# The low part of an expert tile's second half in two operations, and weight splits moved behind it

## What was changed

It has three parts. `hidden_low` makes the second half's low part in two operations of 256 columns, blocks 4 and 5 and then 6 and 7, each with its own increment of `hg_low`; the first half stays one operation. TensorE's counts become 3t+1, 3t+2 and 3t+3, and a wait stands ahead of blocks 6 and 7 (in tile 0 too). In `tile`, ScalarE's split 3 goes behind `hidden_high(t, 1)`; VectorE's split 2 goes behind `hidden_low(t, 0)` and its split 3 behind `hidden_low(t, 1)`.

```diff
@@ ScalarE, tile @@
                 hidden_high(t, 0)
                 hidden_row(t, 1)
                 gathered_high(t + 1)
-                split(3)
                 hidden_high(t, 1)
-                split(4, 5, 6, 7)
+                split(3, 4, 5, 6, 7)
@@ VectorE @@
             def hidden_low(t, u):
-                part = lambda x: x[:, 4 * u:4 * u + 4].rearrange("p c t -> p (c t)")
                 dve.wait_ge(hg_high, 2 * t + 1 + u)
-                tt(part(hg_l), wide[0][:, u * 512:(u + 1) * 512], part(hg_h).bitcast(F32), ALU.subtract
-                   ).then_inc(hg_low, 1)
+                for c0, c1 in (((4, 6), (6, 8)) if u else ((0, 4),)):
+                    part = lambda x: x[:, c0:c1].rearrange("p c t -> p (c t)")
+                    tt(part(hg_l), wide[0][:, c0 * P:c1 * P], part(hg_h).bitcast(F32), ALU.subtract).then_inc(hg_low, 1)
@@ VectorE, tile @@
-                split(0, 1, 2)
+                split(0, 1)
                 hidden_low(t, 0)
+                split(2)
                 gathered_low(t + 1)
-                split(3)
                 hidden_low(t, 1)
-                split(4, 5, 6, 7)
+                split(3, 4, 5, 6, 7)
                 scaled(t)
@@ TensorE, tile @@
-                    pe.wait_ge(hg_low, 2 * t + 1)
+                    pe.wait_ge(hg_low, 3 * t + 1)
                     down_part(t, o, range(2))
                     turn_h(t, 1)
                     down_part(t, o, range(2, 4))
-                    pe.wait_ge(hg_low, 2 * t + 2)
-                    down_part(t, o, range(4, 8))
+                    pe.wait_ge(hg_low, 3 * t + 2)
+                    down_part(t, o, range(4, 6))
+                    pe.wait_ge(hg_low, 3 * t + 3)
+                    down_part(t, o, range(6, 8))
@@ TensorE, tile 0 @@
                 keep_warm(2)
                 turn_x(1)
+                pe.wait_ge(hg_low, 3)
                 down_part(0, 1, range(6, 8))
```

## The program it belongs to

```python
x = attention(q, k, v, n_global, n_local)        # windowed, 2 x 8 heads, 768 positions, head size 64
x = g(x @ w_in) @ w_out                          # 1536 tokens, 512 -> 2048 -> 512, leaky g
logits = x @ w_gate + modality_bias[modality_id] # 8 experts
e_idx = argmax(logits, axis=1); gate_w = softmax(logits)[e_idx]
for e in range(8):
    mask = e_idx == e
    h = np.maximum(x[mask] @ w1[e], 0.0)         # 512 -> 1024
    out[mask] = gate_w[mask, None] * (h @ w2[e]) # 1024 -> 512
```

## The kernel as it stood

| | |
|---|---|
| median of 3 runs | 606.67 us (605.24 to 608.75) |
| the profiled execution, its own time | 606.72 us |
| its span | 604.9 us |
| TensorE matmuls busy | 585.3 us, 97% |
| VectorE busy | 329.6 us, 54% |
| ScalarE busy | 187.8 us, 31% |
| GpSimd busy | 120.3 us, 20% |
| mean granted TensorE clock | 0.993 |
| stage loads, 32 of 512 KB, issue to landing | 6.1 us |

### Its profile

The page is one execution under the profiler, slowest core; times in us unless marked ns, Lnnn a source line. Parts: engine busy times, 40 slices in busy tenths (PEclk is TensorE's granted clock), DMA queues, the critical chain, the costliest instruction groups (busy, mean ns, idle before and its releaser), DMA issues.

```text
span 604.9 us, 10652 instructions
## 1 busy us (share of the span) xinstructions
PE 585.3 (97%) x3319; PEld 490.0 (81%) x3320; DVE 329.6 (54%) x831; ACT 187.8 (31%) x435; POOL 120.3 (20%) x187
## 2 busy tenths in 40 slices
PE   7999999999999999999999999999999998999995
PEld 4777777888989998899988999887777776777774
DVE  5877788697544455445545566773212388621211
ACT  4888887442010000100000005122211477521121
POOL 4444543997000000000000000001111111211120
PEclk9999999999999999999999999988999999999999
DMA  7965642463010000100001026107311189011110
GB/s 150 205 134 99 136 116 72 140 190 90 1 53 1 0 2 0 52 0 0 0 1 52 1 75 221 43 10 268 116 35 35 52 272 316 23 52 35 35 51 16
DMA packets 74544, 47.63 MB, mean 79 GB/s; under 512 B 52751, under 2 KB 60943, under 8 KB 74512
## 3 DMA queue, kind: packets, MB, share of 16 engines
q1 hardware_dynamic: 70288, 39.50, 23.6%
q0 software_dynamic: 2480, 7.34, 3.6%
q10 hardware_dynamic: 1744, 0.39, 0.3%
HBM read 40.93 MB, written 7.08 MB: 79 GB/s over the span
## 4 chain that ended last, share of the span: by engine, by line
PE 84%; DVE 5%; issue 4%; ACT 2%; SPq 2%; DVEq 1%; DMA 1%; ACTq 0%
PE wide L1241 12%; PE wide L1243 11%; PE wide L1242 11%; PE bank L1241 11%; PE bank L1243 10%; PE bank L1242 10%; PE wide L1229 9%; PE bank L1483 4%; PE wide L1463 2%; PE wide L1339 2%; ACT p_sc L515 1%; PE bank L1475 1%; DVE h_act L864 1%; SPq L377 1%; DVE h_l L867 1%
## 5 line engine op out<-in xcount | busy, mean ns | idle before, releaser
L864 DVE TENSOR_SCALAR h_act<-bank,alpha_sb 128x384 f32<-128x384 f32 x62 | 38.3, 617 | 109.5 <-PE bank L1243 109.5
L1241 PE MATMUL bank<-x_hl,wts 128*128 (+1 forms) x248 | 85.3, 344 | 0.0
L1243 PE MATMUL bank<-x_hl,wts 128*128 (+1 forms) x248 | 83.6, 337 | 0.0
L1242 PE MATMUL bank<-x_hl,wts 128*128 (+1 forms) x248 | 83.3, 336 | 0.0
L1241 PE MATMUL wide<-wts,h_h 128*128 128x512 f32 x192 | 75.7, 394 | 2.3 <-DVE h_l L867 2.3
L1243 PE MATMUL wide<-wts,h_l 128*128 128x512 f32 x192 | 75.9, 395 | 0.0
L1242 PE MATMUL wide<-wts,h_h 128*128 128x512 f32 x192 | 75.7, 394 | 0.0
L1241 PE MATMUL wide<-wts,hg_h 128*128 (+1 forms) x120 | 51.8, 432 | 5.5 <-DVE hg_l L1122 5.0
L1122 DVE TENSOR_TENSOR hg_l<-wide,hg_h 128x512 fp32r<-128x512 f32 x30 | 20.7, 691 | 61.9 <-ACT hg_h L603 61.9
L1241 PE MATMUL bank<-wts,xg_h 128*128 (+1 forms) x120 | 49.6, 413 | 0.3 <-DVE xg_l L1116 0.3
L1241 PEld LDWEIGHTS bank<-x_hl,wts 128*128 128x128 f32 x248 | 46.7, 188 | 1.7
(11 more groups left out here) (211 smaller groups left out, 1027.5 us busy)
## 6 DMA issues: line engine op xcount, KB each, us to landing
stage<-in_moe_w SPq DMA_DIRECT2D x32, 512.0 KB, 6.1
ring<-in_moe_w_in SPq DMA_DIRECT2D x16, 256.0 KB, 2.9
ring<-in_moe_w_out SPq DMA_DIRECT2D x16, 256.0 KB, 2.8
v_raw<-in_v SPq DMA_DIRECT2D x16, 192.0 KB, 2.8
x_scratch<-x2row SPq DMA_DIRECT2D x4, 768.0 KB, 4.3
k_raw<-in_k SPq DMA_DIRECT2D x14, 192.0 KB, 3.4
q_raw<-in_q SPq DMA_DIRECT2D x14, 192.0 KB, 3.9
v_win<-in_v SPq DMA_DIRECT2D x16, 96.0 KB, 2.6
```

Of the source, the lines that this page charges most:

```text
L864: link(ts(h, acc, 0.0, alpha_sb[:, j:j + 1], ALU.min, ALU.mult))
L1241: pe.matmul(acc, lhs[0], rhs[0], start=start, stop=False)
L1242: pe.matmul(acc, lhs[0], rhs[1], start=False, stop=False)
L1243: return pe.matmul(acc, lhs[1], rhs[0], start=False, stop=stop)
```

## Expected

TensorE was taken to bound plain tiles, with a 0.36 us hole, and VectorE those splitting the next expert's weights. 3.3 + 0.75 = 4.0 us off 606.7 gave 602.7 us, range 601.2 to 605.5 (8 in 10).

## On the chip

Change in run time: -0.7%.

The change makes the kernel faster: 602.25 us, the median of 12 runs (599.84 to 603.11), against 605.78 us for the kernel before (12 runs). The ratio is 0.993 with a 95% interval of 0.9915 to 0.9945, that is 3.3 to 5.1 us less. The two medians lie 3.5 us apart. Forecast were 602.7 us and 4.0 us less.

What follows compares the result with a forecast made beforehand.

Steps and rivals of the forecast that it cites:

- The early release: Ahead of block 4, the first half-size operation ends 0.27 us earlier; gained in 12 of 15 tiles, 3.3 us.
- The changed counts (3t+1 for 2t+1) are free: TensorE's waits on hg_low: the new count values cost and gain nothing.
- The new wait is free: TensorE ahead of blocks 6 and 7: the added wait was taken at nothing, 0.34 us if it really stops.
- Rival 3: Wait ahead of blocks 6 and 7 stops weight prefetch: 4.8 us cost against 4.0 gained, 607.5 us; chance 0.08.
- The first fresh tile's hole (0.75): First tile splitting the next expert's weights: hole ahead of the first down matmul closes, 0.75 us gained.
- So the period stays 14.0: Between tiles splitting the next expert's weights: VectorE's piece moves behind the second half, period stays 14.0 us, nothing added.
- the sign against its account: Tiles splitting the next expert's weights: a period differing from 14.0 by over 0.3 us makes the order edit's account wrong.
- the fifth piece takes the place of the saved one: VectorE, second and third weight-splitting tiles: piece saved ahead of the first half is added behind the second, five for four.
- The hole of "about 1.2": TensorE in the second and third weight-splitting tiles: holes grow from 0.89 and 0.96 to about 1.2 us.
- Rival 1: Weight-splitting tiles give nothing or cost, VectorE's period growing up to 1.14 us twice: 605.0, or 603.4 us; chance 0.13.
- rival 2: Ahead of block 4, TensorE's restart sets the hole, so half operations bring little: 604.8 to 606.0 us; chance 0.12.
- Rival 4: Longer holes in weight-splitting tiles let TensorE's clock fall to 1.2 GHz, 1.2 us a fall, 605.1 us; chance 0.04.

Runs made afterwards that it cites:

- the late wait: Changed kernel, but TensorE waits for both half operations ahead of block 4, not ahead of block 6; one execution: plain tile 12.89 us.
- counts alone: Kernel before, second half's operation whole but counting 2, TensorE's waits at 3t+1 and 3t+3, no further wait; one execution: plain tile 12.88 us.
- edit 1 alone: Changed kernel with the pieces in the order of before; two operations, new wait and counts kept; ratio to before 0.994, median 603.0 us.
- The order alone: Kernel before with only the new order of pieces 2 and 3 on VectorE and piece 3 on ScalarE; ratio 0.9986, median 605.26 us.
- the one-and-three cut: Changed kernel, second half's operation cut after block 4 (128 columns, then 384) instead of after block 5; ratio to before 0.9888, median 599.04 us.

## Looking back

### Why the prediction was right, and where its terms were off

The direction and both mechanisms held, and so did the size: 4.0 us forecast, 3.3 to 5.1 measured, 3.5 between the medians, 4.95 in the traced tiles. That 602.7 came within 0.5 us of the median of 602.25 is in part luck. The forecast started 0.9 us above the 12-run median of before (606.7 against 605.78), and its terms were 0.95 us short of what the tiles gave. With both put right it would have been 600.8, 1.4 us below the measured median. Where that 1.4 is stays open: each kernel has one traced execution, and the time ahead of tile 1 varies by more than that. By the steps:

- **The early release (12 x 0.27 = 3.3 us): right, slightly too large.** The whole plain tile gained 0.31, but the release is worth 0.25 us (the late wait) or 0.24 (counts alone against edit 1 alone) in a plain tile. The price of the operation, 419 ns, came out as 420. The Trainium skill ("VectorE: DVE Perf Modes", the TRN2 errata section) gives (N + 151) / 0.96 ns for a float tensor-tensor. By it the estimates for 512, 256 and 128 columns are 691, 424 and 291 ns; the rows agree, with 691, 420 and 291. Its advice against small tiles didn't decide here, since the hole ended with the first operation and the extra work lay in idle time: a pair takes 0.76 us, only 0.07 more than the whole, not 0.15, as the two overlap.
- **"The changed counts (3t+1 for 2t+1) are free": wrong, by a gain.** They took a semaphore instruction off the path and alone are worth 0.07 us in a plain tile and 0.11 and 0.09 in the two VectorE-bound ones. In ten plain distances that is 0.7 us, which the sum had at nothing.
- **The new wait is free: right.** 0.23 us across it. Rival 3, the slower one, is out.
- **The first fresh tile's hole (0.75): right.** The order alone gave 0.71. That distance fell by 0.98 in all, which holds the 0.31 of the plain tile ahead of it.
- **"So the period stays 14.0": the step that failed.** It is 13.69 and 13.75, 0.57 us in the two that the sum had at nothing; the prediction had itself named a difference of over 0.3 as the sign against its account, and 0.30 and 0.27 lie at that edge. The order alone gives 13.80 and 13.85, the counts alone 13.88 and 13.93; the two gains, 0.18 and 0.10 on average, add up to the 0.28 measured. The working had taken 1.17 us from yrow to the next piece as fixed (it became 0.98) and 0.34 from hg_l to TensorE (it became 0.23). That the fifth piece takes the place of the saved one was right, and moving piece 3 into idle time proved it. The hole of "about 1.2" was 0.86 in the first for the same reason: 0.89 + 0.27 - 0.3. In the second the same sum gives 0.96 and the row has 0.81; that 0.15 isn't explained.
- **Rival 1** (cost in the fresh tiles) and **rival 2** (the restart sets the hole) are out, the second by the one-and-three cut. **Rival 4** didn't come: from 496 to 510 us, with a hole in it, the clock was full.

```profile
496.00:510.00 14.00, 13.19 (x62) 10.35 (x62) 12.13 (x14) 10.41 (x13) 2.63 (x3) 1.00 0.92 311
```

- **The chances:** by the prediction's own shares, the rest of the forecast and of rival 1, rivals 2 and 4 and two thirds of rival 3 come to 0.38 and not 0.36, and what is left of rival 3 to 0.03 and not 0.05.

### What to carry to other kernels

When an engine waits for the tail of a chain, cut the last link so that its first part holds just what the next instructions need, and choose the cut by the hole: here a quarter of the operation closed it where a half left 0.1 us. When a helper engine sets the pace, moving its work behind the urgent operation removes the delay once (0.71 us here) and leaves the period nearly as long (0.2 us less); the period falls in full only if the work goes where the engine is idle. Here ScalarE's copy had to move as well, since VectorE's subtraction waits for it. Compare by distances between the same instruction in successive tiles: a mean of ten showed differences of 0.07 us where medians of whole runs could not tell 1 us from nothing.

### What was not expected of the hardware

- A second wait on one instruction wasn't free here: its semaphore instruction is shown with 51 ns, but the instruction behind it starts 0.11 us after it, and without it the step from the transposes to the first down matmul shrank from 0.46 to 0.36 us.
- Reading into registers whether a tile is fresh and which expert it needs, with the branches, takes VectorE's stream 2.39 us in the two fresh tiles read (before and changed kernel). Behind a full row of pieces all but 0.23 to 0.52 us of it is hidden, but in a tile bound by VectorE that rest is on the path. Where VectorE was idle before yrow, 1.67 us stand open ahead of the first piece.
- TensorE's fall to half clock around tile 0 comes at 395 us in one execution (before) and only at 407 us in another (changed kernel), in kernels that are alike up to there, and the first has a second fall at 408 us. Both profiles of this comparison lose time there, and not the same.
